# Low parts of the input pieces on GpSimd and g in PSUM, for the first 64 slots of an attention and two-layer kernel

## What was changed

It acts on slots below 64 alone. GpSimd makes the low part of the 76 pieces of kinds k, v, q, w and o whose split stands ahead of y(63) in the plan; VectorE keeps the others, and the count of low parts is now two semaphores. g is written back over h in its PSUM bank instead of in a float buffer in SBUF, so its high and low parts are made from PSUM, and h(s) waits until the low part of g(s - 2) is made, not only g(s - 2) itself. The transposes of the scores of four second attentions, (0, 1), (1, 0), (1, 1) and (2, 0), move from BACK to MID of their slot, ahead of h(s + 2) in the plan.

```diff
--- before.py
+++ after.py
@@ -108,9 +108,9 @@
     FRONT[s + ST + 1].append(("packedT", b))
 
 
-def _second_attention(b, c, at, norm=3):
+def _second_attention(b, c, at, norm=3, turn2=BACK):
     FRONT[at].append(("scores2", b, c))
-    BACK[at].append(("turn2", b, c))
+    turn2[at].append(("turn2", b, c))
     BACK[at + 1].append(("max2", b, c))
     MID[at + 2].append(("exp2", b, c))
     BACK[at + 2].append(("sum2", b, c))
@@ -121,20 +121,20 @@
     for _half in range(2):
         FRONT[2 * _n - 4 + _half].append(("mixA", 0, _n, _half))
         OUT[2 * _n - 4 + _half].append(("mixAout", 0, _n, _half))
-_second_attention(0, 1, 4)
+_second_attention(0, 1, 4, turn2=MID)
 BACK[9].append(("attn", 0, 1))
 _first_attention(1, 5, 7)
-_second_attention(1, 0, 19)
+_second_attention(1, 0, 19, turn2=MID)
 BACK[24].append(("attn", 1, 0))
 for _n in range(4):
     for _half in range(2):
         FRONT[21 + 2 * _n + _half].append(("mixA", 1, _n, _half))
         OUT[21 + 2 * _n + _half].append(("mixAout", 1, _n, _half))
 _first_attention(2, 29)
-_second_attention(1, 1, 31, 9)
+_second_attention(1, 1, 31, 9, MID)
 BACK[42].append(("attn", 1, 1))
 _first_attention(3, 42, 7)
-_second_attention(2, 0, 44)
+_second_attention(2, 0, 44, turn2=MID)
 _second_attention(2, 1, 47, 9)
 BACK[51].append(("attn", 2, 0))
 for _p in range(1, B // 2):
@@ -285,6 +285,11 @@
 
 PIECES = [e[1] for e in PLAN if e[0] == "split"]
 PIECE_NO = {p: n for n, p in enumerate(PIECES)}
+
+
+POOL_SLOTS = 64
+BY_POOL = [p for p in PIECES if p[0] in "kvqwo" and PLACE["split", p] < PLACE["y", POOL_SLOTS - 1]]
+BY_DVE = [p for p in PIECES if p not in BY_POOL]
 RAWS = [p for p in PIECES if p[0] != "s"]
 RAW_NO = {p: n for n, p in enumerate(RAWS)}
 AHEAD = RAW_NO["g", EARLY_KEEPS - 1, 0]
@@ -376,7 +381,7 @@
         packT = packT_[:, :].rearrange("p (x h i n) -> p x h i n", x=2, h=2, i=2)
         both = both_[:, :].rearrange("p (x h i n) -> p x h i n", x=2, h=2, i=2)
 
-        gF = f(2304, 576).rearrange("p (s n) -> p s n", s=2)
+        minus = f(2304, 576).rearrange("p (s n) -> p s n", s=2)
         ystage = f(2880, 1152).rearrange("p (m n) -> p m n", m=KD)
         nmax1, sum1, rec1, eps1 = f(4032, 2), f(4034, 2), f(4036, 2), f(4038, 2)
         max2, sum2, rec2 = f(4040, 18), f(4058, 18), f(4076, 18)
@@ -476,7 +481,8 @@
         ident_zeroed, ident_ready = sem("ident_zeroed"), sem("ident_ready")
         both_zeroed, both0_zeroed, packF_zeroed = sem("both_zeroed"), sem("both0_zeroed"), sem("packF_zeroed")
         nalpha_ready = sem("nalpha_ready")
-        piece_high, piece_split, piece_left = sem("piece_high"), sem("piece_split"), sem("piece_left")
+        piece_high, piece_left = sem("piece_high"), sem("piece_left")
+        piece_split, input_split = sem("piece_split"), sem("input_split")
         p_high, p_split = sem("p_high"), sem("p_split")
         scores1_done, max1_ready, exp1_done, rec_ready, den1_step = (
             sem("scores1_done"), sem("max1_ready"), sem("exp1_done"), sem("rec_ready"), sem("den1_step"))
@@ -561,6 +567,14 @@
             return (f(4224, 1024) if j < EARLY_KEEPS else late_sums[:, :])
 
 
+        def g_of(s):
+
+            return hb[s % 2][:, 0:CH] if s < POOL_SLOTS else minus[:, s % 2, :]
+
+        def low_of(p):
+
+            return (input_split, BY_POOL.index(p) + 1) if p in BY_POOL else (piece_split, BY_DVE.index(p) + 1)
+
         def unsplit(p):
 
             return weight_sums(p[1])[:, 512 * p[2]:512 * p[2] + 512] if p[0] == "s" else raw(p)
@@ -586,7 +600,7 @@
 
             def load(p):
                 if RAW_NO[p] >= RING:
-                    once.wait_ge(piece_split, PIECE_NO[RAWS[RAW_NO[p] - RING]] + 1)
+                    once.wait_ge(*low_of(RAWS[RAW_NO[p] - RING]))
                 dst = raw(p)
                 if p[0] == "k":
                     src = kT[p[1], p[2], :, :]
@@ -638,7 +652,7 @@
                 else:
                     once.wait_ge(attn_split, NCH)
                     once.wait_ge(attnF_ready, NCH - 1)
-                    once.wait_ge(piece_split, PIECE_NO["s", EARLY_KEEPS - 1, 1] + 1)
+                    once.wait_ge(*low_of(("s", EARLY_KEEPS - 1, 1)))
                 once.wait_ge(y_stored, 16 * min(NCH, -(-(START_OF[r] + 2 * HALF[r]) // CH)))
                 for k in ks:
                     sp.dma_start(yraw[:, k, :, 0:HALF[r]],
@@ -733,6 +747,15 @@
         @block.gpsimd
         def _(pool):
             once = Once(pool)
+            def input_low(p):
+                k, c = piece_rows(p), piece_columns(p)
+                once.wait_ge(input_split, BY_POOL.index(p))
+                once.wait_ge(both0_zeroed, 1)
+                once.wait_ge(packF_zeroed, before(("split", p), "clear") + 1)
+                once.wait_ge(piece_high, PIECE_NO[p] + 1)
+                nc.gpsimd.tensor_tensor(piece(p)[k, 1, c], unsplit(p)[k, c], piece(p)[k, 0, c].bitcast(F32), ALU.subtract
+                                        ).then_inc(input_split, 1)
+
             pool.dma_start(alphas, alpha).then_inc(alpha_landed, 16)
             nc.gpsimd.memset(ident, 0.0).then_inc(ident_zeroed, 1)
             once.wait_ge(ident_zeroed, 1)
@@ -743,15 +766,18 @@
             once.wait_ge(t1_done, 2)
             nc.gpsimd.memset(f(4224, 512), 0.0).then_inc(both0_zeroed, 1)
             for e in PLAN:
-                if e[0] == "clear":
+                if e[0] == "split" and e[1] in BY_POOL:
+                    input_low(e[1])
+                elif e[0] == "clear":
                     if e[1] == 1:
                         once.wait_ge(pT_done, 2)
                     else:
                         once.wait_ge(packT_done, e[1] - 1)
+                    once.wait_ge(input_split, sum(p in BY_POOL for p in PIECES[:before(e, "split")]))
                     nc.gpsimd.memset(f(7104, 512), 0.0).then_inc(packF_zeroed, 1)
                 elif e[0] == "keep":
                     p = pieces_of(e)[0]
-                    once.wait_ge(piece_split, PIECE_NO[p] + 1)
+                    once.wait_ge(*low_of(p))
                     if e[1] >= NT2:
                         for s in range(1 if e[2] == 0 else 2):
                             pool.dma_start(dS[e[1] - NT2, e[2], s], piece(p)[:, :, 256 * s:256 * s + 256].bitcast(F32)
@@ -958,7 +984,7 @@
                     once.wait_ge(attn_split, 2 * b + c + 1)
                 if c == 0 and j % 4 == 0:
                     once.wait_ge(mix_split, mixed_by(b, j // 4))
-                once.wait_ge(gF_done, s - 1)
+                once.wait_ge(g_split if s - 2 < POOL_SLOTS else gF_done, s - 1)
                 for half in range(2):
                     mm = product(hb[s % 2][:, 0:CH], hl(lambda x: mixed[:, b % 2, x, half, j * P:(j + 1) * P]),
                                  hl(lambda x: attn[:, x, half, c * CH:(c + 1) * CH]), half == 0, half == 1)
@@ -1211,7 +1237,7 @@
                     once.wait_ge(rec_ready, 2 * (b - 1))
                 sums = before(e, "sums") // 2
                 if sums:
-                    once.wait_ge(piece_split, PIECE_NO["s", sums - 1, 1] + 1)
+                    once.wait_ge(*low_of(("s", sums - 1, 1)))
                 nc.scalar.activation(s1[:, half, :].rearrange("p (c n) -> p c n", c=2), scores,
                                      ACT.Exp, bias=nmax1[:, half:half + 1], accum_out=sum1[:, half:half + 1]
                                      ).then_inc(exp1_done, 1)
@@ -1272,13 +1298,14 @@
 
             def neg(s):
                 once.wait_ge(h_done, s + 1)
-                once.wait_ge(g_split, s - 1)
-                nc.scalar.activation(gF[:, s % 2, :], hb[s % 2][:, 0:CH], ACT.Relu, scale=-1.0).then_inc(neg_done, 1)
+                once.wait_ge(gF_done if s - 2 < POOL_SLOTS else g_split, s - 1)
+                nc.scalar.activation(minus[:, s % 2, :], hb[s % 2][:, 0:CH], ACT.Relu, scale=-1.0
+                                     ).then_inc(neg_done, 1)
 
             def g_hi(s):
                 once.wait_ge(gF_done, s + 1)
                 once.wait_ge(y_done, s - 1)
-                copy(g[:, s % 2, 0, :], gF[:, s % 2, :]).then_inc(g_high, 1)
+                copy(g[:, s % 2, 0, :], g_of(s)).then_inc(g_high, 1)
 
             def y_copy(c):
                 once.wait_ge(y_stored, 16 * c)
@@ -1349,7 +1376,7 @@
                 once.wait_ge(tile_done, NTILES * r + TILE_NO["B11", PAIRS - 1] + 1)
                 if r == 0:
                     once.wait_ge(y_stored, 16 * NCH)
-                    once.wait_ge(piece_split, len(PIECES))
+                    once.wait_ge(piece_split, len(BY_DVE))
                 once.wait_ge(out_stored[11], 16 * r)
                 copy(lead[:, :, 0:HALF[r]], acc[:, 0:2, 0:HALF[r]]).then_inc(lead_copied, 1)
 
@@ -1440,11 +1467,10 @@
             def subtract(dst, x, high):
                 return nc.vector.tensor_tensor(dst, x, high.bitcast(F32), ALU.subtract)
 
-            def split(p):
-                n = PIECE_NO[p]
-                k, c = piece_rows(p), piece_columns(p)
```

(19 more changed lines are left out.)

## The computation

```python
# attention, batch 8, 8 heads, 576 tokens, head size 64, 32 packed queries p
p_packed = softmax_attention(p, k, v)
x = softmax_attention(q, p_packed, p_packed)      # to 4608 x 512
# first layer, d_ff 2048, a leaky activation with a slope per column
h = x @ w_in
g = maximum(h, 0) + alpha * minimum(h, 0)
y = g @ w_out
# second layer, d_ff 1536
out = (silu(y @ w_gate) * (y @ w_val)) @ w_down
```

## Baseline

| | |
|---|---|
| time, median of 3 | 1597.16 us (1597.05 to 1597.82) |
| the profiled execution's own time | 1597.42 us |
| its span | 1595.2 us |
| TensorE busy | 1562.7 us (98%) |
| VectorE busy | 1148.5 us (72%) |
| ScalarE busy | 728.5 us (46%) |
| GpSimd busy | 76.3 us (5%) |
| granted TensorE clock | 1.0 of full speed |

### Profiler output for the unedited kernel

One profiled execution on the slowest core, in us unless ns is written; L12 is line 12 of the kernel. 1 busy time (PEld: TensorE's weight loads), 2 busy tenths in 40 slices (PEclk: granted clock), 3 DMA queues, 4 the chain that ended last, 5 costly groups with the idle time before them and its releaser, 6 DMA issues.

```text
span 1595.2 us, 24866 instructions
## 1 busy us (share of the span) xinstructions
PE 1562.7 (98%) x9330; PEld 1436.2 (90%) x9330; DVE 1148.5 (72%) x2010; ACT 728.5 (46%) x1475; POOL 76.3 (5%) x123
## 2 busy tenths in 40 slices
PE   8999999999999999999999999999999999999999
PEld 5899988989999999999988888888888889999998
DVE  5777679868698687987865577556765685667666
ACT  4565568555685656745532144223412252233223
POOL 0000000100001000014300000000000000000000
PEclk9999999999999999999999999999999999999999
DMA  7343225523345233338665665766667667877856
GB/s 269 111 126 115 79 73 161 166 87 120 115 123 178 65 131 121 98 147 293 213 219 192 238 212 178 245 235 217 192 213 237 215 200 248 300 271 238 290 203 218
DMA packets 132502, 293.15 MB, mean 184 GB/s; under 512 B 13456, under 2 KB 41120, under 8 KB 132384
## 3 DMA queue, kind: packets, MB, share of 16 engines
q1 hardware_dynamic: 120544, 249.08, 49.0%
q0 software_dynamic: 11840, 42.48, 7.0%
HBM read 239.61 MB, written 51.90 MB: 183 GB/s over the span
## 4 chain that ended last, share of the span: by engine, by line
PE 80%; DVE 13%; ACT 3%; issue 2%; DMA 1%; ACTq 0%; DVEq 0%
PE acc L986 9%; PE side L778 9%; PE side L779 9%; PE side L780 9%; PE h L778 8%; PE h L780 8%; PE h L779 8%; PE acc L990 5%; PE acc L778 5%; PE acc L780 4%; PE acc L779 4%; DVE piece L1441 3%; DVE mixed L1441 2%; DVE floats L1633 2%; DVE g L1441 1%
## 5 line engine op out<-in xcount | busy, mean ns | idle before, releaser
L986 PE MATMUL acc<-g,w 128*128 128x288 f32 x1792 | 272.4, 294 | 0.0
L986 PEld LDWEIGHTS acc<-g,w 128*128 128x128 f32 x1792 | 249.0, 188 | 0.0
L1119 ACT ACTIVATE g<-floats 128x288 fp32r<-128x288 f32 x256 | 113.8, 444 | 223.3 <-DVE floats L1633 152.5
L1441 DVE TENSOR_TENSOR g<-floats,g 128x288 fp32r<-128x288 f32 x256 | 115.2, 450 | 68.0 <-ACT g L1119 66.5
L1323 ACT ACTIVATE rows_b<-side 128x512 f32<-128x512 f32 (+1 forms) x60 | 33.4, 557 | 285.6 <-PE side L780 285.6
L1441 DVE TENSOR_TENSOR piece<-floats,piece 128x512 fp32r<-128x512 f32 (+3 forms) x217 | 143.5, 682 | 25.2 <-ACT piece L1119 22.5
L778 PE MATMUL h<-attn,mixed 128*128 128x288 f32 x512 | 157.8, 308 | 3.5 <-DVE floats L1633 2.1
L1633 DVE SCALAR_TENSOR_TENSOR floats<-floats,h 128x288 f32<-128x288 f32 x256 | 130.4, 509 | 39.9 <-ACT floats L1276 38.3
L990 PE MATMUL acc<-g,w 128*128 128x288 f32 x896 | 156.2, 296 | 0.2 <-DVE g L1441 0.2
L780 PE MATMUL h<-attn,mixed 128*128 128x288 f32 x512 | 151.3, 295 | 0.0
L779 PE MATMUL h<-attn,mixed 128*128 128x288 f32 x512 | 151.2, 295 | 0.0
(11 more groups left out here) (284 smaller groups left out, 3810.5 us busy)
## 6 DMA issues: line engine op xcount, KB each, us to landing
ring<-w_scratch SPq DMA_DIRECT2D x90, 512.0 KB, 4.4
wring<-d_scratch SPq DMA_DIRECT2D x168, 256.0 KB, 2.9
ring_c<-w_scratch SPq DMA_DIRECT2D x60, 512.0 KB, 4.1
w_scratch<-piece POOLq DMA_DIRECT2D x36, 512.0 KB, 4.0
floats<-w_in SPq DMA_DIRECT2D x64, 256.0 KB, 3.2
ring_b<-w_scratch SPq DMA_DIRECT2D x30, 512.0 KB, 4.8
d_scratch<-piece POOLq DMA_DIRECT2D x42, 256.0 KB, 3.8
ring<-d_scratch SPq DMA_DIRECT2D x42, 256.0 KB, 3.0
```

The lines of the kernel that those rows point to most:

```text
L986: pe.matmul(acc[:, m, 0:CH], w2[:, j, x, m * P:(m + 1) * P], g[:, s % 2, 0, :], start=False, stop=False)
L1119: return nc.scalar.activation(dst, src, ACT.Copy, **kw)
L1441: return nc.vector.tensor_tensor(dst, x, high.bitcast(F32), ALU.subtract)
```

## Forecast, written ahead of the run

TensorE was taken as the bound, with 12.5 us idle from 20 to 250 us; 1.0 us for turned scores, 2.4 for other named waits and 0.8 for unnamed ones made 4.2 us, so 1593.0 us, range 1589.0 to 1598.5.

## On the chip

Change in run time: -0.42%.

The changed kernel takes 1590.72 us (1589.46 to 1592.18, six runs) beside 1597.12 us before (1596.74 to 1599.64, six runs). The ratio is 0.9958, with an interval of 0.9945 to 0.997: 6.4 us off, about two thirds of the 9.4 us that seemed in reach in the early stretch.

A forecast was written before the change was run, and what follows sets the result against it.

The forecast's parts named there:

- The turned scores: Second attentions' score transposes, moved earlier: 1.0 us counted, of 1.7 us of TensorE waits for VectorE there.
- The bound: TensorE at full granted clock, 20 to 250 us: busy 217.5 of 230.0 us, at most 12.5 us winnable, some 9.4 in reach.
- The way to the gain: Early stretch: low parts leave VectorE (75% to about 53%) for GpSimd; only queueing behind 0.7 us pieces goes.
- shorter waits: TensorE's early waits: 2.4 us from the other 4.3 us of named waits, 0.8 us for shorter ones not named.
- g in PSUM changes g's four steps by little: First 64 slots: g in PSUM hardly alters its steps; no gain counted; h's stricter wait needs a low part a slot earlier.
- The strongest way to the other side: GpSimd subtraction at 2 us or more, or SBUF hold-ups making k and w pairs late ten times by 0.6 us: 1603 us.
- the term for GpSimd: Early low parts moved to GpSimd: 2.4 us of the other named waits and 0.8 us of unnamed shorter waits.

## Looking back

### Why the prediction came near in its time, and which of its parts were wrong

The main cause of the measured 6.4 us is that VectorE was relieved of 76 subtractions (the low parts of input pieces) without being held up by GpSimd, which took them: 4.0 us by the ratio, and it needs both GpSimd and g in PSUM. The turned scores (the transposes for four second attentions, moved ahead of other work in the plan) give the rest, 2.4 to 2.7 us. GpSimd alone lost 2.6 us, and g in PSUM alone gained 1.6 us. The eight combinations, by ratios to the kernel before (1597.7 us):

| what was changed | ratio | us against before |
|---|---|---|
| low parts on GpSimd | 1.0016 (1.0007 to 1.0025) | +2.6 |
| g in PSUM | 0.999 (0.9981 to 0.9998) | -1.6 |
| turned scores | 0.9984 (0.9975 to 0.9993) | -2.6 |
| GpSimd and turned scores | 1.0 (0.9991 to 1.0009) | 0.0 |
| g in PSUM and turned scores | 0.9977 (0.9967 to 0.9986) | -3.7 |
| GpSimd and g in PSUM | 0.9975 (0.9964 to 0.9986) | -4.0 |
| all three | 0.9958 (0.9945 to 0.997) | -6.7 |

The three alone add up to -1.6 us, and together they give -6.7. The 5 us between are the interaction of GpSimd and PSUM: moving the low parts to GpSimd costs 2.6 us with g in SBUF, and gains 2.4 us (without the turned scores) or 3.0 us (with them) with g in PSUM. Each of these differences is sure to about 2 us; that both pairs give 5.0 to 5.6 us makes the interaction surer than one of them. The traces show its mechanism. With only the low parts moved to GpSimd, 25 of 61 low parts of g began while a GpSimd subtraction ran, and took 1.12 us on average; the other 36 took 0.45. With g in PSUM as well they took 0.45 us whether GpSimd ran or not.

- **The bound was right.** The prediction held that TensorE, at the full granted clock, had 12.5 us of idle time from 20 to 250 us and that some 9.4 us were in reach. The kernel got 6.4, and the first four chunks of 16 slots got shorter by 6.4 us; TensorE's idle time in the stretch fell to 7.7 us.
- **The way to the gain was half right.** The prediction held that only queueing behind pieces of 0.7 us would go, and that GpSimd at twice VectorE's time would keep up. GpSimd's subtraction took 1291 ns beside VectorE's 687, 107 us busy of 230, and no wait of TensorE for a low part that GpSimd makes shows in the changed kernel. VectorE's share fell to 60%, where the prediction had 53%. The 3.2 us that it put on shorter waits (2.4 and 0.8) are close to the 2.4 to 3.0 us that GpSimd adds beside g in PSUM, but they were not counted on g in PSUM, and without it GpSimd cost 2.6 us. So that agreement is luck. TensorE's waits for pp (an operand of matmuls laid between the slots), the largest that the prediction named, fell from 2.8 to 0.9 us with g in PSUM alone, rose to 3.5 us with GpSimd alone, and are gone with both.
- **The step that failed is "g in PSUM changes g's four steps by little".** It was judged from the rows of a kernel in which GpSimd did nothing. With g back in SBUF and the rest of the change kept, the kernel took 1597.88 us, and the low part of g 731 ns in place of 449. By itself PSUM gave 1.6 us, which the sum did not have, and beside GpSimd 6.6 us.
- **The turned scores were mis-sized.** 1.0 us was counted, of a visible 1.7. They gave 2.6 us alone. Only 1.7 us of gaps name them, both in the third chunk (1.30 and 0.38 us); that chunk got 2.2 us shorter, and the rest is not tied to a wait by these traces.
- **The strongest way to the other side was the right one to fear.** The prediction named that the engines hold each other up in SBUF, with 1603 us. It is real: GpSimd alone gave 1600.36 us. But it placed the harm in late pieces of k and w; it came by way of the low part of g, which every slot makes, and the change took just that out of the way by moving one operand.

So the predicted 1593.0 us were near the 1590.7 measured in part by luck: the term for the turned scores was too low, that for PSUM stood at nothing, and the term for GpSimd came out about right only because of the PSUM part, whose effect on it was not in the sum.

The Trainium skill, page "SBUF — State Buffer", section "Who interferes with whom", says that a VectorE instruction with two SBUF inputs contends with a GpSimd instruction that reads SBUF, that one with at most one SBUF input outside the 2-port modes does not, and that the loser waits for the whole instruction. The traces agree in the means of g's low part, 447 to 731 ns from two SBUF operands and 449 with one in PSUM, and of two other instructions with both operands in SBUF, 752 to 1026 and 752 to 952. The same skill's "GPSIMD Engine Reference", section "Engine selection", puts a two-input elementwise operation at about twice VectorE's time; here it was 1.88 times.

From the first h to the fourth store of y the kernel before took 232.5 us, with GpSimd alone 234.7, with g in PSUM alone 232.2, with both 229.5 and with the turned scores as well 226.1. So these single traces put 4.9 us of interaction into the four chunks, 2.7 of them into the first. TensorE's named waits there account for part of it, those for pp above all.

Open: where the rest goes, as it stands inside TensorE's modelled busy time. The 61 low parts of g between 20 and 250 us took 16.9 us more with GpSimd alone (724 against 447 ns), far more than the kernel lost, so most of that was off the path. Moving g to PSUM also moved two waits, those of h and of relu(-h), and made ScalarE's rounding of g shorter (411 in place of 444 ns); no kernel had these without the moved operand, so their share in the 6.6 us is not shown apart. What the normalization and attn, still held up in the changed kernel, would give from PSUM was not tried.

### What to carry to other kernels

Before moving elementwise work to GpSimd, list what VectorE runs at that time with both operands in SBUF, and look first at the instruction that stands on TensorE's path: if one operand can stay in PSUM, the move can pay; if not, it can turn into a loss. Here the move cost 2.6 us with g in SBUF and gained 2.4 us with g in PSUM. A part of a change that looks neutral in the old trace may be what makes another part pay, so test parts out of the whole as well as alone. And measure a bound engine between points of the program that mean the same in both kernels, not by its idle time alone: with only GpSimd's part in place, a wait of 0.16 us for a low part of g stood inside TensorE's busy time.

### What the runs showed of the hardware

- With g in SBUF and the pieces' low parts on GpSimd, a VectorE subtraction of 288 columns from two SBUF operands that began while a GpSimd subtraction ran took up to 1.56 us instead of 0.45. 23 of 25 ended 0.30 to 0.32 us after GpSimd's, the other two 0.39 and 0.40.
- With one of its two operands in PSUM the same subtraction took 0.45 us in all 28 cases in which GpSimd was at work, as in the 36 in which it was not. VectorE's low parts of 512 columns whose source is in PSUM took 686 ns before and 689 after.
- GpSimd itself lost little: its subtractions of 512 columns took 1291 ns on average beside g in PSUM and 1306 ns beside g in SBUF.
- GpSimd's subtraction took 1291 ns for 512 columns and 1453 for 576, 2.5 ns for each further column; 64 rows in place of 128 took 1294 ns (three of them), as long as 128.
